# Expert weight loads that are issued without waiting for the gather, and an index table built ahead of the owners

## What was changed

SyncE issues the w1 part of turn 1 right behind turn 0, and the rest of turn 1 after turn 0 is counted, without waiting for the gather. In the turns from 3 on, the w1 part of a turn is issued once its buffer is free; then the turn ahead is counted; then the w2 part is issued. VectorE turns the index table into `idx` ahead of the owners, with a semaphore `idx_done` of its own, and `routed` is raised behind the counts. GpSimd issues the first gather upon `idx_done` and reads the slot count behind it.

```diff
             load(0, up + down)
+            load(1, up)
             count(0)
-            sp.wait_ge(gathered, 16)
-            load(1, up + down)
+            load(1, down)
             load(2, up)
             count(1)
             load(2, down)
-            count(2)
             sp.wait_ge(routed, 1)
             for turn in range(BUFS, NE):
                 done = NE - turn + BUFS
                 sp.wait_ge(y_ready, number(sp, sizei[0:1, done:done + 1], SLOTS) + 1)
-                load(turn, up + down)
-                count(turn)
+                load(turn, up)
+                count(turn - 1)
+                load(turn, down)
+            count(NE - 1)
...
+            dve.wait_ge(table_ready, 1)
+            link(nc.vector.tensor_scalar(idxf[:], bank[:, 2, COLS:2 * COLS], 128.0, EMPTY, ALU.mult, ALU.add))
+            link(nc.vector.tensor_tensor(idxf[:], bank[:, 2, 0:COLS], idxf[:], ALU.add))
+            nc.vector.tensor_copy(idx[:], idxf[:]).then_inc(idx_done, 1)
             link(nc.vector.tensor_tensor(stop[:], start[:], nt[:], ALU.add))
...
-            link(nc.vector.tensor_copy(sizei[:], sizes[:]))
-            dve.wait_ge(table_ready, 1)
-            link(nc.vector.tensor_scalar(idxf[:], bank[:, 2, COLS:2 * COLS], 128.0, EMPTY, ALU.mult, ALU.add))
-            link(nc.vector.tensor_tensor(idxf[:], bank[:, 2, 0:COLS], idxf[:], ALU.add))
-            nc.vector.tensor_copy(idx[:], idxf[:]).then_inc(routed, 1)
+            nc.vector.tensor_copy(sizei[:], sizes[:]).then_inc(routed, 1)
...
-            pool.wait_ge(routed, 1)
-            n = number(pool, sizei[0:1, 0:1], SLOTS)
...
+            pool.wait_ge(idx_done, 1)
             gather(0)
+            pool.wait_ge(routed, 1)
+            n = number(pool, sizei[0:1, 0:1], SLOTS)
             gather(1)
             gather(2)
```

More of the change, by code:

```diff
@@ L1186, in experts @@
             "step", "routed", "table_ready", "sum_ready", "best_done", "shifted_done", "exp_done", "total_done", "gate_done"))
-        lane_done = sem("lane_done")
+        lane_done, idx_done = sem("lane_done"), sem("idx_done")
         lanef_done = sem("lanef_done")
```

## The program it belongs to

```python
N, D, E, F = (3072, 384, 8, 1024)
skip_score = x @ w_skip
do_compute = skip_score > 0
out = x.copy()
xc = x[do_compute]
logits = xc @ w_gate
e_idx = np.argmax(logits, axis=1)
probs = softmax(logits)
gate_w = probs[np.arange(len(xc)), e_idx]
for e in range(E):
    mask = e_idx == e
    h = np.maximum(xc[mask] @ w1[e], 0.0)
    y[mask] = gate_w[mask, None] * (h @ w2[e])
out[do_compute] = xc + y
```

## Baseline

| | |
|---|---|
| median of 3 runs | 1016.64 us (1013.85 to 1016.77) |
| the profiled execution | 1015.68 us, span 1013.9 us |
| TensorE busy | 923.3 us (91% of the span) |
| VectorE busy | 594.2 us (59%) |
| ScalarE busy | 477.3 us (47%) |
| GpSimd busy | 260.2 us (26%) |
| granted TensorE clock, mean | 0.965 |
| landing of w1h, w1l, w2h, w2l of a turn, median from issue | 6.5, 10.3, 13.9, 18.4 us |

### One profiled run, no edit

The page is one execution under the profiler, slowest core; times in us unless marked ns, Lnnn a source line. Parts: engine busy times, 40 slices in busy tenths (PEclk is TensorE's granted clock), DMA queues, the critical chain, the costliest instruction groups (busy, mean ns, idle before and its releaser), DMA issues. The chain is left out here.

```text
span 1013.9 us, 25501 instructions
## 1 busy us (share of the span) xinstructions
PE 923.3 (91%) x9651; PEld 779.1 (77%) x9652; DVE 594.2 (59%) x1206; ACT 477.3 (47%) x850; POOL 260.2 (26%) x250
## 2 busy tenths in 40 slices
PE   5799998999998799999999999999963879999996
PEld 3688887788877688888888888888842768888895
DVE  6688887888874766545445454454454443544543
ACT  3477666776775655434434344444320322333331
POOL 3656665666660000000000000000001222233232
PEclk9799999999999899999999999999985998999998
DMA  6123332333214696664775756756558988717610
GB/s 150 43 55 94 84 91 62 86 93 93 59 34 128 221 314 243 204 244 169 245 235 199 238 206 203 237 185 233 202 208 290 388 312 287 281 45 279 232 66 11
DMA packets 97279, 178.77 MB, mean 176 GB/s; under 512 B 7866, under 2 KB 66546, under 8 KB 97200
## 3 DMA queue, kind: packets, MB, share of 16 engines
q1 hardware_dynamic: 93392, 169.54, 50.8%
q0 software_dynamic: 2944, 6.75, 2.0%
q10 hardware_dynamic: 864, 1.34, 0.4%
HBM read 111.09 MB, written 68.92 MB: 178 GB/s over the span
## 5 line engine op out<-in xcount | busy, mean ns | idle before, releaser
L1012 DVE TENSOR_TENSOR g<-r 128x512 f32<-128x512 f32 x96 | 66.4, 692 | 177.4 <-ACT r L945 177.1
L945 ACT ACTIVATE r<-bank_d 128x512 f32<-128x512 f32 x96 | 57.4, 598 | 211.3 <-PE bank_d L1083 211.3
L1081 PE MATMUL bank_d<-xh,wi_l 128*128 128x512 f32 x288 | 114.9, 399 | 5.3 <-DVE wi_l L994 5.3
L1398 POOL MEMSET xg<- 128x393 f32 x1 | 0.4, 428 | 449.9 <-POOLq L799 449.9
L1081 PE MATMUL bank_d<-gh,wo_l 128*128 128x512 f32 x288 | 112.9, 392 | 0.0
L1082 PE MATMUL bank_d<-xl,wi_h 128*128 128x512 f32 x288 | 112.9, 392 | 0.0
L1083 PE MATMUL bank_d<-xh,wi_h 128*128 128x512 f32 x288 | 112.8, 392 | 0.0
L1082 PE MATMUL bank_d<-gl,wo_h 128*128 128x512 f32 x288 | 112.2, 390 | 0.0
L1083 PE MATMUL bank_d<-gh,wo_h 128*128 128x512 f32 x288 | 112.2, 389 | 0.0
L460 DVE TENSOR_TENSOR yh<-bank_a,ch 128x512 f16<-128x512 f32 x144 | 92.4, 682 | 33.6 <-PE bank_a L583 33.5
L331 ACT ACTIVATE P<-bank_a 128x512 f16<-128x512 f32 x120 | 65.4, 596 | 78.6 <-PE bank_a L601 78.5
(11 more groups left out here) (180 smaller groups left out, 2005.8 us busy)
## 6 DMA issues: line engine op xcount, KB each, us to landing
er<-w SPq DMA_DIRECT2D x48, 512.0 KB, 5.2
w_high<-eh SPq DMA_DIRECT2D x48, 512.0 KB, 2.7
w_low<-el SPq DMA_DIRECT2D x48, 512.0 KB, 3.9
w1h<-w_high SPq DMA_DIRECT2D x8, 1536.0 KB, 6.5
w1l<-w_low SPq DMA_DIRECT2D x8, 1536.0 KB, 10.3
w2h<-w_high SPq DMA_DIRECT2D x8, 1536.0 KB, 13.9
w2l<-w_low SPq DMA_DIRECT2D x8, 1536.0 KB, 18.4
x_rows<-row SPq DMA_DIRECT2D x24, 196.5 KB, 3.3
```

Of the source, the lines that this page charges most:

```text
L945: nc.scalar.activation(r[:, f % 2], bank[:, f % 4, :], ACT.Relu).then_inc(r_done, 1)
L1012: nc.vector.tensor_tensor(g[:, f % 2], r[:, f % 2], r[:, f % 2], ALU.mult).then_inc(g_done, 1)
L1081: mm(dst, al, bh, start=first, stop=False)
```

## A guess before measuring

The expert stage was taken as bound by weight loads until its fifth row block is through, then by TensorE. 1016.6 less 10 (turn 3) less 1 (the start) was given as 1005.5 us, range 1002 to 1012.

## Measured

Faster: a run takes 0.6% less time than it did.

The kernel took 1009.40 us (median of 15 runs, 1005.70 to 1013.57) against 1015.39 us before (15 runs): ratio 0.994, 95% interval 0.9929 to 0.9951, so 6 us or 0.6% faster. (The 1016.64 us that the forecast starts from is the median of three of these 15 runs.) The profiled execution has a span of 1007.6 us against 1013.9.

What follows compares the result with a forecast made beforehand.

Steps and rivals of the forecast that it cites:

- 10 from turn 3: Ahead of the fifth block: 10 of 11.2 us excess come back when turn 3's weights are issued sooner.
- the start: Start of the expert stage: index ready near 770.6, gather leaves 3 us sooner but shares DMA with a load; 1 us gain.
- the size of the wait with what stands behind it: Fourth to fifth block: 8.5 us TensorE wait plus about 2.7 us of half-clock matmuls, 11.2 us excess.
- the count behind the next turn's issue: Turn 3's count stands behind turn 4's first two issues: a stall of 0.5 to 1.5 us.
- nothing changes behind turn 3: Rest of the stage: everything behind turn 3 keeps its distance.
- when turn 3 goes out: SyncE issues turn 3 once turn 0's two blocks are done, near 807 instead of 817.3; it lands near 827.
- the loads that were taken to run without gaps: Weight loads up to turn 3: 17.5 us a load without gaps, so turn 3 lands near 827.

## Looking back

### Why the gain was predicted, and why it was 6 us and not 11

The main cause: before, TensorE stood idle for 8.5 us ahead of its sixth `up`, because SyncE issued the weights of turn 3 only after those of turn 2 had landed and been counted, 62.6 us into the expert stage; they landed at 83.7 us. The change issues turn 3 at 57.8 us, as soon as the two blocks that use turn 0's weights are done, and it lands at 77.9 us, 5.7 us sooner. TensorE's wait falls to 0.4 us, its clock no longer drops in it, and the rows of the fifth block, which TensorE makes behind the sixth `up`, come 7.4 us sooner (at 88.5 us and not 95.9). The whole stage is 7.2 us shorter in the profiles, the kernel 6.0 us in the medians (1009.40 against 1015.39 us). That the earlier issue of turn 3 does this is shown by a pair of kernels that differ only in the order of counts and issues from turn 3 on, both with the early index and with turn 1 behind the first gather: with the new order turn 3 went out 6.7 us sooner and landed 4.1 us sooner, and the fifth block's rows came 3.8 us sooner.

The forecast was a gain of 11 us (by its own terms 1016.6 less 11 is 1005.6 us, not 1005.5): 10 from turn 3 and 1 from the start. The direction and the mechanism were right, and the time lies in the range, but the gain came out little more than half as large.

- **Right: the size of the wait with what stands behind it.** The wait of 8.5 us was priced with 2.7 us of matmuls at a lowered clock behind it, 11.2 us, of which 10 were to come back. The stretch from the fourth block's rows to the fifth's fell by 10.9 us, from 21.1 to 10.2, and its clock stayed at 1.00 where it had averaged 0.76. But 3.6 us of it are no gain, since the blocks ahead came that much later, and 7.4 us are left. With SyncE's new program alone the same stretch also took 10.2 us, although turn 3 went out at 62.8 us, no sooner than before; the kernel gained 0.25%.
- **Right: the count behind the next turn's issue costs little.** The forecast gave it 0.5 to 1.5 us. TensorE's wait there was 0.4 us, and with the counts put back in the old order the stretch took 9.6 us against 10.2.
- **Right: nothing changes behind turn 3.** The rest took 155.1 us before and 155.3 after.
- **The step that was mis-sized: when turn 3 goes out.** The forecast put its issue near 807 us of the profile, 52 us into the stage, and its landing near 827, 72 us into it. It was issued at 57.8 and landed at 77.9. Even without any delay 807 was too early: it is 2.4 us ahead of the end of turn 0's blocks in the profile before, where the forecast gave the start only 1 us. And those blocks came 3.3 us later. Turn 2 had landed by then, so the loads that were taken to run without gaps stopped for 4 us (the DMA share was 0.47 from 804 to 814 us). The landing was to come 11.4 us sooner than before and came 5.7 us sooner, so half of the forecast gain is gone with this.
- **Why the blocks came late: the third gather.** The sum let everything between the start and turn 3 run at its old pace. Before, the gather for the third block took 6.0 us beside the loads, TensorE stood idle for 1.1 us waiting for it, and its clock stayed at 1.00. In the change that gather took 7.31 us, the idle time was 2.4 us, and in the 7 us behind it the granted clock averaged 0.75, with matmuls of 0.34 us at full clock and 0.52 us at half of it. This makes up nearly all of the 3.1 us that the stretch of the first block lost: 1.3 us of longer idle time and about 1.6 us of slower matmuls. The Trainium skill, in "DMA: Bandwidth & Descriptors", section "Issuing engines are not separate DMA queues", says that transfers started by different engines run on the same 16 DMA engines and interleave; the 3.1 us of a gather alone against 6.0 and 7.3 us beside loads agree. On the clock, the Trainium skill, in "TensorE: Matmul & The Clock Gate", section "What's actually happening", has two rates, 1.2 and 2.4 GHz, set by how busy the engine has lately been; the 0.75 behind the idle time, an average of the two, agrees. Why the gather took 7.3 us and not 6.0 stays open. It is not the early loading of turn 1 alone: with the old program of SyncE and only the index and first gather earlier, it took 7.4 us as well, and there the loss of 2.7 us in this stretch cost nothing, since TensorE still waited 5.7 us for turn 3. It counts in the change because turn 3 is now released by these blocks. With turn 2 held until the third gather had landed, the gather took 3.13 us, turn 3 landed 2.9 us sooner than in the change, and the kernel took 1005.25 us, 8.5 us less than the kernel before in the same set of runs (1013.79).
- **A bit off: the start.** The forecast counted 1 us of gain, from a gather issued 3 us sooner that takes longer under a load. It was issued 2.7 us sooner and took 6.00 us where it had taken 3.10, so the first block began 0.2 us later. With turn 1 held until the gather had landed, the gather took 3.2 us and the first block began 3 us sooner.

The two parts of the change, timed alone, gave 0.43% (the earlier index and gather) and 0.25% (SyncE's program), both together 0.60%. In the profiles the two together shorten the stage by more than their sum, 7.2 us against 2.9 and 2.8, but the timed runs do not show that. Within SyncE's part, two edits reach the same end: with turn 1 loaded early and the old order of counts the stage took 242.5 us, with turn 1 behind the gather and the new order 243.4, with both 243.7. The change needed only one of them. Which of these three is the fastest is not settled: their intervals overlap.

### What to carry to other kernels

When a load is late, look for what its issue waited for: here the buffer had been free for 8 us (from 809.4 to 817.3 in the profile before), and the issuing engine's program stood at the count of another load. Once such a wait is gone, the work ahead of it sets the pace: a delay there that the wait had hidden now counts, as the slower third gather did here. A wait can also vanish only because the work ahead of it came later, so compare when the load lands and when the block behind it is done, and not the wait alone. Before letting loads run ahead, list the small latency-bound transfers that will then share the DMA engines with them (here the gathers), price each at what it takes beside a load, and add the clock that TensorE loses if it waits for one. It can pay to hold back a load that nobody needs yet until such a transfer has landed: here the stage was 3.4 us shorter so in the profile, though the timed intervals with and without the hold overlap.

### What the runs showed of the hardware that was not expected

- A gather of 128 rows took 3.1 to 3.2 us alone. Beside a stream of weight loads the first three gathers of the expert stage took 5.6 to 7.6 us, over the seven kernels.
- While TensorE waited for the third gather, its granted clock stayed at 1.00 over an idle time of 1.1 us, and averaged 0.75 over the 7 us behind one of 2.4 us. What came in the 6.4 us ahead of the two was the same (5.2 us busy, at 1.00). The length of the idle time alone does not decide it: in the kernel with the old program of SyncE and the earlier index, an idle time of 2.5 us at the same place, with the same work ahead of it, was followed by a clock of 1.00.
- The fifth 1.5 MB transfer queued on SyncE kept it at the issue for 8.61 us, where the four ahead of it took 0.4 to 1.0 us each; a queue that is let run ahead also holds up the program behind it. Later in the stage the fourth transfer of a turn was already held, for 5.60 us at turn 3.
